# w loads spread over the slots, head 0's k swapped by engines, and bank evictions ahead of the low half of the transposed probabilities

## The edit

The w rows are no longer loaded all at once in `sp_start`: each is loaded three slots ahead of the slot in which its first half is split. Head 0's k is swapped by two engine copies, the upper half onto the lower by ScalarE behind the `qk` eviction and the lower half onto the upper by VectorE, each waiting for the evictions of k. In each slot VectorE does its other jobs ahead of `dve_pt_lo`; before, it did them behind it.

```diff
--- before.py
+++ after.py
@@ -395,15 +395,16 @@
         sp_load_v(sp, 0, 0)
         sp_load_wo(sp, 0)
         wait_all(sp, ready(0, *head_jobs(0)))
-        sp_swap_k(sp, 0, 0)
         sp_load_qk(sp, 1)
         for n in range(1, 4):
             sp_load_wo(sp, n)
         sp_load_w3(sp, 0)
-        for n in range(2 * KX):
-            src, to = (w1, w1_raw) if n < KX else (w2, w2_raw)
-            cols = slice(0, FF if n < 2 * KX - 1 else FF // 2)
-            sp.dma_start(to[:, n % KX, cols], src[n % KX * P:(n % KX + 1) * P, cols]).then_inc(w_landed[n], 16)
+
+    def sp_load_w(sp, n):
+
+        src, to = (w1, w1_raw) if n < KX else (w2, w2_raw)
+        cols = slice(0, FF if n < 2 * KX - 1 else FF // 2)
+        sp.dma_start(to[:, n % KX, cols], src[n % KX * P:(n % KX + 1) * P, cols]).then_inc(w_landed[n], 16)
 
     def sp_window(sp, b):
         for s in slots(b):
@@ -415,6 +416,8 @@
                 _, i, e = W34_AT[s - 1]
                 if e == 1 and i < KF - 1:
                     sp_load_w3(sp, i + 1)
+            if key_of(b) == 0 and s + 3 in W_SLOTS and W_SLOTS.index(s + 3) % 2 == 0:
+                sp_load_w(sp, W_SLOTS.index(s + 3) // 2)
             if key_of(b) == 0 and s == W2_REST:
                 for e in range(2):
                     wait_job(sp, 0, ("w34", KF - 1, e))
@@ -692,6 +695,9 @@
         elif kind == "qk":
             nc.scalar.mul(q_st[:, odd, FULL * P:S], acc[:, 0:REM], SCALE)
             nc.scalar.copy(k_st[:, odd, 0, FULL * P:S], acc[:, P:P + REM]).then_inc(bank_free[bank], 1)
+            if first(b, i):
+                wait_all(act, read(0, ("k", 0), ("qk", 0)))
+                nc.scalar.copy(k_st[0:D, 0, 1, :], k_st[D:P, 0, 0, :].bitcast(F32)).then_inc(k_swapped[0], 16)
         elif kind == "pv":
 
             to, of = (slice(D, P), slice(0, D)) if odd else (slice(0, D), slice(D, P))
@@ -910,6 +916,9 @@
 
     def dve_window(dve, b):
         for s, jobs in slots(b).items():
+            if s == -FIRST:
+                wait_all(dve, read(0, ("k", 0), ("qk", 0)))
+                nc.vector.tensor_copy(k_st[D:P, 0, 1, :], k_st[0:D, 0, 0, :].bitcast(F32)).then_inc(k_swapped[0], 16)
             sums, others = split_jobs(jobs)
             if tile_there(b, s):
                 dve_mask(dve, b, s)
@@ -923,10 +932,10 @@
                 dve_inverse(dve, b, s)
             for job in sums:
                 dve_job(dve, b, job)
+            for job in others:
+                dve_job(dve, b, job)
             if tile_there(b, s - 2):
                 dve_pt_lo(dve, b, s - 2)
-            for job in others:
-                dve_job(dve, b, job)
             if key_of(b) == 0 and s - 1 in WO_SLOTS:
                 n = WO_SLOTS.index(s - 1)
                 dve.wait_ge(wo_hi_made, n + 1)
```

## What the kernel has to compute

```python
# attention: q, k, v are (4, 8, 576, 64), float32
scores = scale * np.matmul(q, k.transpose(0, 1, 3, 2))
thresh = np.max(scores, axis=-1, keepdims=True) - tau
scores = np.where(scores >= thresh, scores, -1000000000.0)
scores = scores - np.max(scores, axis=-1, keepdims=True)
attn = np.exp(scores)
attn = attn / (np.sum(attn, axis=-1, keepdims=True) + 1e-09)
attn_out = np.matmul(attn, v)
x = attn_out.transpose(0, 2, 1, 3).reshape(2304, 512)
# gated block: w1, w2 (512, 1024), w3 (1024, 1024), w_out (1024, 512)
x = ((x @ w1) * (x @ w2) @ w3) @ w_out
# second block: w_in (512, 2048), w_out2 (2048, 512)
h = x @ w_in
out = (h * (1.0 / (1.0 + np.exp(-h)))) @ w_out2
```

## Where the time went without the edit

| what | value |
|---|---|
| time, median of 3 runs | 1115.44 us |
| profiled execution, its own time | 1114.96 us |
| its span | 1113.2 us |
| PE busy | 1064.8 us (96%) |
| DVE / ACT / POOL busy | 550.9 / 528.5 / 550.3 us |
| pt_lo on VectorE (L878, 128x512) | x160, 626 ns each |
| k_st to k_st, the swap DMAs | x64, 2.5 us from issue to landing (median) |

### Its profile

One profiled execution on the slowest core, in us unless ns is written; L12 is line 12 of the kernel. 1 busy time (PEld: TensorE's weight loads), 2 busy tenths in 40 slices (PEclk: granted clock), 3 DMA queues, 4 the chain that ended last, 5 costly groups with the idle time before them and its releaser, 6 DMA issues.

```text
span 1113.2 us, 22499 instructions
## 1 busy us (share of the span) xinstructions
PE 1064.8 (96%) x7680; PEld 1010.3 (91%) x7680; DVE 550.9 (49%) x1477; ACT 528.5 (47%) x1223; POOL 550.3 (49%) x869
## 2 busy tenths in 40 slices
PE   4788889999999999999999899999999999999998
PEld 3778788999999999999999899989899899898997
DVE  5577777777767777767677331342112121121120
ACT  5466666766666656666666342324133142241330
POOL 5476667756657656576566222564142251341431
PEclk9899999999999999999999999999999999999999
DMA  7413221222121222211210310500100001001000
GB/s 252 112 50 77 64 67 45 46 54 54 36 70 35 49 57 46 54 45 44 64 42 23 123 57 11 211 11 29 39 6 31 19 19 38 9 28 38 9 10 19
DMA packets 84456, 58.29 MB, mean 52 GB/s; under 512 B 63504, under 2 KB 72208, under 8 KB 83856
## 3 DMA queue, kind: packets, MB, share of 16 engines
q1 hardware_dynamic: 84368, 57.17, 18.2%
HBM read 38.27 MB, written 9.44 MB: 43 GB/s over the span
## 4 chain that ended last, share of the span: by engine, by line
PE 87%; DVE 3%; issue 3%; ACT 2%; POOL 2%; SPq 2%; DMA 1%; POOLq 0%; ACTq 0%
PE tr_ps L632 18%; PE acc_ps L552 17%; PE sc_ps L615 17%; PE acc_ps L564 9%; PE acc_ps L537 6%; PE sc_ps L484 6%; PE tr_ps L498 5%; PE acc_ps L584 4%; PE acc_ps L513 3%; DVE prob L857 1%; PE acc_ps L522 1%; DVE neg_max L843 1%; PE acc_ps L539 1%; SPq L355 1%; DVE w3t_lo L904 1%
## 5 line engine op out<-in xcount | busy, mean ns | idle before, releaser
L1046 POOL TENSOR_TENSOR g_lo<-gate,g_hi 128x256 fp32r<-128x256 f32 x144 | 107.9, 752 | 244.7 <-ACT g_hi L819 244.6
L980 POOL TENSOR_SCALAR prob<-prob,row_inv,p_add 128x576 f32<-128x576 f32 (+1 forms) x160 | 133.6, 835 | 134.3 <-DVE row_inv L872 134.3
L810 ACT ACTIVATE sig<-sc_ps 128x256 f32<-128x256 f32 x144 | 55.4, 384 | 256.4 <-PE sc_ps L615 256.4
L615 PE MATMUL sc_ps<-u_hi,wi_hi 128*128 128x256 f32 x576 | 162.1, 282 | 1.4 <-DVE gate L951 1.4
L615 PE MATMUL sc_ps<-u_lo,wi_hi 128*128 128x256 f32 x576 | 162.0, 281 | 0.0
L615 PE MATMUL sc_ps<-u_hi,wi_lo 128*128 128x256 f32 x576 | 161.8, 281 | 0.0
L552 PE MATMUL acc_ps<-x_hi,w_hi 128*128 128x288 f32 x512 | 156.1, 305 | 5.4 <-POOL x_lo L1026 3.6
L552 PE MATMUL acc_ps<-x_lo,w_hi 128*128 128x288 f32 x512 | 150.8, 295 | 0.0
L552 PE MATMUL acc_ps<-x_hi,w_lo 128*128 128x288 f32 x512 | 150.7, 294 | 0.0
L857 DVE SCALAR_TENSOR_TENSOR prob<-sc_ps,thresh,prob 128x576 f32<-128x576 f32 (+1 forms) x160 | 129.4, 809 | 19.4 <-ACT prob L659 19.4
L843 DVE TENSOR_REDUCE neg_max<-sc_ps 128x1 f32<-128x576 f32 (+1 forms) x160 | 120.0, 750 | 30.9 <-PE sc_ps L484 30.9
(11 more groups left out here) (103 smaller groups left out, 2585.5 us busy)
## 6 DMA issues: line engine op xcount, KB each, us to landing
k_st<-k_st SPq DMA_DIRECT2D x64, 144.0 KB, 2.5
u_dram<-u_sb SPq DMA_DIRECT2D x32, 144.0 KB, 1.8
u_raw<-u_dram SPq DMA_DIRECT2D x9, 512.0 KB, 3.8
out_dram<-o_sb SPq DMA_DIRECT2D x18, 256.0 KB, 2.0
qk_nat<-in_q_dram SPq DMA_DIRECT2D x32, 128.0 KB, 2.1
qk_nat<-in_k_dram SPq DMA_DIRECT2D x32, 128.0 KB, 2.4
v_raw<-in_v_dram SPq DMA_DIRECT2D x32, 128.0 KB, 2.2
w_row<-in_moe_w_dram SPq DMA_DIRECT2D x8, 512.0 KB, 4.2
```

Source lines behind the costliest of these rows:

```text
L615: last = nc.tensor.matmul(sc_ps[:, m // 2 % 2, m % 2, 0:CH], w[:, m * P:(m + 1) * P], x[:, kt, :], start=(kt == 0 and n == 0), stop=(kt == ...
L980: nc.gpsimd.tensor_scalar(p, p, row_inv[0:m, s % 2:s % 2 + 1], p_add[0:m, :], ALU.mult, ALU.add).then_inc(normed, 1)
L1046: nc.gpsimd.tensor_tensor(g_lo[:, m, :], gate[:, m % 2, :], g_hi[:, m, :].bitcast(F32), ALU.subtract).then_inc(g_lo_made, 1)
```

## Measured

The edit cost 0.65% of the run time.

The changed kernel takes 1123.08 us (median of 4 runs, 1122.69 to 1123.59) against 1115.91 us for the kernel before on the same chip: ratio 1.0065, interval 1.005 to 1.008. It is 7.2 us slower. Forecast were 1105.5 us, between 1101 and 1110, and a faster kernel.

The account below looks back on a forecast made before the run. The prediction took TensorE to bound nearly all of the kernel, except the start and first window. From 1115.4 us it took 7.6 (start) and 2.5 (order), giving 1105.3; it predicted 1105.5 us, between 1101 and 1110.

Parts of the forecast that it names:

- The forecast for the start: Start and first window: head 0 swapped on engines, w loads off the queue; w34 starts near 27.4 instead of 35.04, 7.6 us saved.
- The reason given for keeping the gain: Behind w34's start: the 7.6 us shift is kept because everything behind it is bound by TensorE.
- the value put on VectorE's order: First window, TensorE's waits for w3t_lo and w_lo: 2.5 us of 12.8 us counted as gained by the new order.
- In the later windows TensorE hides the order either way: Windows after the first: VectorE's new order neither gains nor costs time; no term in the sum.
- The way to the other side: Windows 1 to 3: VectorE waits for b before pt_lo; 0.1 us in some 120 slots loses 12 us, about 1118 us.

## Looking back

### Why the forecast of a faster kernel was wrong

**The main cause.** The new order on VectorE, the evictions of the accumulator banks ahead of pt_lo (the low half of the transposed probabilities), costs 13.3 us by itself: put alone into the kernel before, it took 1128.61 us against 1115.32 us. Taken out of the changed kernel it gives 15.7 us back. The new loads and the new swap bring 7.9 us by themselves: without the new order the changed kernel took 1107.43 us. The sum of the two, +5.4 us, comes near the measured +7.2 us.

**The forecast for the start held in its size.** It said that with head 0's k swapped on the engines and the w loads out of the queue, the first products of w34 (w3 times w_out, the dense work of the first window) would start near 27.4 us instead of 35.04, and that the 7.6 us are kept because TensorE bounds what follows. With the start changed alone, w34 started at 27.39 us and the span was 7.2 us shorter. The two waits of TensorE for the swap DMAs, 3.63 and 9.41 us, became 1.26 us for ScalarE's copy and 2.4 us for a mask of VectorE. The reason given for keeping the gain does not hold in the first window: there TensorE is 88% busy (106.2 of the 120 us from 60 to 180 us, kernel before), and a chain through VectorE and ScalarE sets the pace. That chain started earlier too: with the start changed alone, 6.7 of the 7.7 us were left at the first P x V (probabilities times values), and as much at the eighth, the last of the window. The other 1.0 us went at the lower clock: behind the first w34 the granted clock was 0.50 from 27 to 31 us and 0.73 in the next two us, against 0.50 from 35 to 37 us and 0.79 in the next two in the kernel before.

**The step that failed is the value put on VectorE's order.** The forecast counted 2.5 us as gained, out of 12.8 us (in 18 waits, not the 19 it says) that TensorE waited in the first window for VectorE to make the low halves of w3t (w3 transposed) and of w34, which frees their banks. It saw that in part of the slots ScalarE's high half comes last, so that nothing is gained and the next mask comes 0.6 us later, and it took that for a deduction from a gain. It is a loss, and it is on the path. In the first window the kernel runs on a chain, with VectorE 76% busy (91.5 of the 120 us from 60 to 180 us, kernel before): w34's low half (w_lo in the trace), mask, row maximum, exp on ScalarE, w3t's high half on ScalarE (behind exp in its order), w3t's low half, P x V. Before, the chain took 3.12 us from w_lo to w3t's low half (w3t_lo) and 0.74 us from there to P x V; with the new order, a pt_lo in each of these two stretches, 3.71 and 1.37 us. That is 1.22 us a head. In the kernel with the new order alone it comes to 8.4 us between the first and the eighth P x V, and 1.4 us before the first.

**Two of the five slots of a head (one slot for each tile of query rows) hold nearly all of that cost.** With the old order in only the first two slots of each head of the first window, the changed kernel took 1112.19 us instead of 1123.08 us, and the period from one P x V to the next went from 20.43 us back to 19.22 us. In the first of them pt_lo stands between w_lo and the next mask (0.6 us); in the second it is the last tile of the head, which P x V itself needs. P x V needs both the bank that w3t's eviction frees and pt_lo. Before, pt_lo was done in the gap in which VectorE waited for ScalarE, and afterwards it was queued behind that gap.

**The slots where the gain is real don't keep it.** These are the other three slots of a head. The wait of the q transpose for w3t_lo fell from 0.93 to 0.34 us, as forecast. But scores in a slot just before it now wait 0.67 us for the mask, which comes later by the pt_lo in front of it. Before there was no such wait.

**"In the later windows TensorE hides the order either way" was wrong by 3.4 us.** With the old order put back there alone, the stretch from the last P x V of the first window to the end took 932.9 us instead of 936.6 us. TensorE's slices show nine tenths and more there, but in 12 of the 24 heads P x V now starts 0.3 us later behind the transposes ahead of it, since it needs the pt_lo that waits behind a b job (a dense product of the batch before); with the old order put back there, all 12 delays were gone. The way to the other side that the forecast named, VectorE waiting for b ahead of pt_lo, was thus the right mechanism, but it was priced at 12 us, for every slot, with about 1118 us as the time. It cost 3.4 to 3.7 us, and the larger loss of the same kind in the first window was not seen.

**What remains.** The two parts, run by themselves, miss the measured +7.2 us by 1.8 us, which is less than their intervals leave open (2.6 us either way for each part). In the one execution of the changed kernel that was traced, about 1.4 us more are seen: in one head P x V ran at the lower clock, and this head took 21.80 us instead of 20.43 us. In the trace with the order alone no head did. Whether this happens in every execution is not known.

The Trainium skill, Perfetto Trace Analysis, section Optimization Strategy, advises to find the gaps of the engine that is to be busy and to ask what releases them, then to make that start sooner. The forecast did this for the bank, and the trace shows that the same has to be asked of the instruction that is moved back: who waits for it, and what stands behind it.

### What to carry to other kernels

An engine that works in order and is idle a quarter of the time can still be the critical one (VectorE, 76% busy in the first window here, 49% over the span, which is the wrong share to look at): an instruction that fills a gap ahead of a wait is free, and the same instruction behind the wait delays everything that follows (0.6 us for each of two such pt_lo in a head here). Before two instructions of an engine are swapped, look up in the timeline which of them is ready first; the one whose input comes later should stand behind unless a run shows otherwise, even if it looks more urgent. And price both sides: who waits for the one moved forward, and who waits for the one moved back, itself included.

### What the runs showed of the hardware

At a wait TensorE can fall to the lower of its two clock levels (1.2 GHz of 2.4), and not always. Stretches of the kernel after (start:end, length, busy us of PE (x instructions), PEld, DVE, ACT, POOL, then granted clock, DMA share, GB/s):

```profile
123.00:124.00 1.00, 0.29 (x3) 0.05 (x1) 0.21 (x1) 1.00 (x5) 0.91 (x2) 1.00 0.51 117
124.00:125.00 1.00, 0.00 (x0) 0.00 (x0) 1.00 (x3) 0.86 (x2) 0.92 (x3) 0.90 0.40 90
125.00:126.00 1.00, 0.84 (x3) 0.87 (x4) 1.00 (x3) 0.00 (x0) 1.00 (x2) 0.50 0.56 126
```

The granted clock falls at the end of the 1.88 us wait for pt_lo and stays at 0.50 until 128 us; that head is 1.37 us longer. The same wait of 1.88 us in the other five heads of this trace left the clock at 1.00, so the wait alone doesn't decide it. It shows once more: behind a wait of 1.52 us for GpSimd the granted clock fell to 0.50 from 182 to 185 us in the kernel with the old order in two slots, and stayed at 1.00 behind the same wait in the kernel before. The Trainium skill, TensorE: Matmul & The Clock Gate, section HAM oscillation, describes such a fall during waits in a loop and half speed in the work that follows. The 0.50 here agrees on the size of the fall; but there the waits are longer and the fall comes at every one of them, and here it came at one of six. No run here shows what picks the head. The run with the old order in windows 1 to 3, in whose profile the granted clock was 1.00 in the first 50 us (0.93 in the kernel after), is also the one whose times scatter most, 1115.4 to 1120.24 us, though hardly more than those of the kernel before, 1113.23 to 1117.65 us. So of two single traces the start is not compared to a microsecond.

The second surprise: from the end of w3t_lo to the first matmul of P x V it is 0.04 us, from the end of pt_lo 0.35 us. Both are waits for VectorE. Why the second is longer was not examined.
